# Rank products moved into the next slot, half-width score table for half tiles, and squares and tables moved in their engines' order

## The diff under test

- `rank_rows` for slot i runs in slot i + 1: between its two products when that is full, between the two transposes of its hidden activations when it is half. `y_rows` therefore moves from before `y_sb` is made to after the dot products.
- Half tiles: `y_half` fills all 128 partitions, the 64 rows twice, each copy scaled by one fused operation; a second table holds embeddings 0 to 3 for the lower 64 partitions and 4 to 7 for the upper, so that four dot products do. ScalarE makes two copies out of bank 4 instead of one, with the scale applied, and waits for that scale.
- Scores, norm and id go to a buffer of their own (`y_pay`), which GpSimd copies into the row buffer in a second copy; `hot1` no longer waits for GpSimd's first copy.
- ScalarE squares a slot's rows in the next slot, after the copy of that slot's successor.
- Layer 0's table is built before VectorE leaves the branch of the attention stage. In layer 1's second slot ScalarE copies the next tile before it takes the gate's exponentials. VectorE waits for GpSimd's last copy before the last `y_rows` of layer 0.

```diff
@@ GpSimd, bin_row
                     pool.wait_ge(L.y, i + (1 + FIRST))
                     hold_pool()
                     nc.gpsimd.tensor_copy(y_row[:, 0:DM], y_sb).then_inc(L.yc, 1)
+                    pool.wait_ge(L.row, i + (1 + FIRST))
+                    hold_pool()
+                    nc.gpsimd.tensor_copy(y_row[:, DM:DM + E + 2], y_pay[:, :]).then_inc(L.yp, 1)
                     pool.wait_ge(L.yc, i + (1 + FIRST))
+                    pool.wait_ge(L.yp, i + (1 + FIRST))
                     pool.wait_ge(L.pos, i + (2 + FIRST))
@@ ScalarE
-                def high_sums(i):
-
+                def other_sums(i):
+
+                    act.wait_ge(L.sc, i + (1 + FIRST))
                     act.wait_ge(L.mm2, i + (1 + FIRST))
                     act.wait_ge(L.y, i + FIRST)
-                    nc.scalar.activation(tmp_b[0:UNIT, :], banks[4][UNIT:P, :], ACT.Copy).then_inc(L.yt, 1)
-
-                def squares(i):
-                    act.wait_ge(L.y, i + (1 + FIRST))
-                    act.wait_ge(L.row, i + FIRST)
+                    if n == 0:
+                        nc.scalar.activation(tmp_b[UNIT:P, :], banks[4][0:UNIT, :], ACT.Copy, scale=scale[0:UNIT, :])
+                    nc.scalar.activation(tmp_b[0:UNIT, :], banks[4][UNIT:P, :], ACT.Copy,
+                                         scale=scale[UNIT:P, :]).then_inc(L.yt, 1)
+
+                def squares_before(L, i):
+                    act.wait_ge(L.y, i + FIRST)
+                    act.wait_ge(L.row, i + (FIRST - 1))
                     nc.scalar.activation(y_sq, y_sb, ACT.Square, accum_out=y_norm[:, :]).then_inc(L.sq, 1)
...
                 relu_full(1)
-                gate_exps(1, 1)
+                if n == 0:
+                    gate_exps(1, 1)
+                    squares_before(L, 1)
                 next_copy(2)
+                if n == 1:
+                    gate_exps(1, 1)
...
                     with act.Fori(mid, end) as i:
                         relu_half(i)
                         gate_exps(i, e)
                         next_copy(i + 1)
-                        high_sums(i)
                         if n == 0:
-                            squares(i)
+                            squares_before(L, i)
+                        other_sums(i)
@@ VectorE
-                    chain(V.tensor_tensor(y_sb[0:UNIT, :], banks[4][0:UNIT, :], tmp_b[0:UNIT, :], ALU.add))
-                    V.tensor_scalar(y_sb[0:UNIT, :], y_sb[0:UNIT, :], scale[0:UNIT, :], None, ALU.mult).then_inc(L.y, 1)
+                    rows = P if n == 0 else UNIT
+                    V.scalar_tensor_tensor(out=y_sb[0:rows, :], in0=banks[4][0:rows, :], scalar=scale[0:rows, :],
+                                           in1=tmp_b[0:rows, :], op0=ALU.mult, op1=ALU.add).then_inc(L.y, 1)
@@ VectorE, next_scores
-                    for e in range(E):
-                        t_ = V.tensor_tensor_reduce(dot_out[e], y_sb, emb[:, e * DM:(e + 1) * DM], 1.0, 0.0,
+                    table, scored_here = (emb_two, E // 2) if half else (emb, E)
+                    for e in range(scored_here):
+                        t_ = V.tensor_tensor_reduce(dot_out[e], y_sb, table[:, e * DM:(e + 1) * DM], 1.0, 0.0,
                                                     ALU.mult, ALU.add, dot[:, e:e + 1])
                     chain(t_)
-                    dve.wait_ge(L.yc, i + (1 + FIRST))
-                    neg = y_row[:, DM:DM + E]
+                    y_rows(i)
+                    issue(V.tensor_tensor(pre1[:, :], pre1[:, :], hot1[:, :], ALU.add))
+                    dve.wait_ge(L.yp, i + FIRST)
+                    neg = y_pay[:, 0:E]
@@ VectorE, slot
-                    if n == 0:
-                        y_rows(i)
                     y_of(i)
...
+                    dve.wait_ge(L.yc, end + FIRST)
                     y_rows(end)
@@ TensorE
-                def rank_rows(L, i):
-
-                    pe.wait_ge(L.hot, i + FIRST)
-                    pe.wait_ge(L.pos, i + FIRST)
+                def rank_rows(L, i, back=0):
+
+                    pe.wait_ge(L.hot, i + (FIRST - back))
+                    pe.wait_ge(L.pos, i + (FIRST - back))
...
                     first_full(L, 0, w1, turned=False)
+                    rank_rows(layers[0], end, 1)
                     pe.wait_ge(layers[0].y, end + FIRST)
...
-                    second_full(L, 0, w2, last_ranks, 1)
+                    second_full(L, 0, w2, last_ranks, 2)
...
                         first_full(L, i, w1)
+                        if n == 0:
+                            rank_rows(L, i, 1)
                         second_full(L, i, w2)
-                        if n == 0:
-                            rank_rows(L, i)
                     with pe.Fori(mid, end) as i:
                         first_half(i, w1)
                         h_turn(i, 0)
+                        if n == 0:
+                            rank_rows(L, i, 1)
                         h_turn(i, 1)
                         second_half(i, w2, e)
-                        if n == 0:
-                            rank_rows(L, i)
```

More of the change, by code:

```diff
@@ L155, in attention_moe_moe @@
         tau_c = sb("tau_c", [P, 2])
+        emb_two = x_tok[:, :, :].rearrange("p j c -> p (j c)")[:, 0:E // 2 * DM]
+        s_emb_two = sem("s_emb_two")
         w1_sb = sb("w1_sb", [P, 2 * KC * FF])
@@ L189, in attention_moe_moe @@
         hot1 = sb("hot1", [P, E])
+        y_pay = sb("y_pay", [P, E + 2])
         pre1 = sb("pre1", [P, E])
@@ L202, in attention_moe_moe @@
         s_iota = sem("s_iota")
+        s_tab_fast = sem("s_tab_fast")
+        s_tab_gen = sem("s_tab_gen")
         s_general = sem("s_general")
@@ L552, in __init__ @@
                 self.sq, self.yc, self.hot, self.rank, self.pos = s("sq"), s("yc"), s("hot"), s("rank"), s("pos")
-                self.row = s("row")
+                self.row, self.yp = s("row"), s("yp")
             def credit(self, eng, name):
@@ L559, in credit @@
                     "dve": [self.y, self.sc, self.pos, self.row, self.d, self.hot],
-                    "pool": [self.yc],
+                    "pool": [self.yc, self.yp],
                     "sp": [],
@@ L992, in load_emb, with load_emb_halves @@
                 act.dma_start(emb, expert_emb.rearrange("e d -> (e d)").partition_broadcast(P)).then_inc(s_emb_ld, 16)
+            def load_emb_halves():
+                act.wait_ge(x_binned, 1)
+                for at, es in ((0, slice(0, E // 2)), (UNIT, slice(E // 2, E))):
+                    act.dma_start(emb_two[at:at + UNIT, :],
+                                  expert_emb[es, :].rearrange("e d -> (e d)").partition_broadcast(UNIT))\
+                        .then_inc(s_emb_two, 16)
             def first_copy():
@@ L1097, in _ @@
                     nc.scalar.activation(emb_root, emb_ss, ACT.Sqrt).then_inc(s_emb_rt, 1)
+                    load_emb_halves()
                     fills(range(0, 1))
-                    squares(0)
                 else:
@@ L1102, in _ @@
                     relu_full(0)
+                    squares_before(layers[0], end)
                     act.wait_ge(x_tile[1], EARLY * TILE_DMAS)
@@ L1108, in _ @@
                 relu_full(1)
-                gate_exps(1, 1)
+                if n == 0:
+                    gate_exps(1, 1)
+                    squares_before(L, 1)
                 next_copy(2)
+                if n == 1:
+                    gate_exps(1, 1)
                 act.sem_inc(L.yt, 1)
-                if n == 0:
-                    squares(1)
                 fills(range(1, E // 2))
@@ L1309, in x_turn, with tables @@
                 squares_turned(x_g).then_inc(L.t1, 1)
-            def tables(n, L):
+            def tables(n, L, link):
                 dve.wait_ge(L.counts, 1)
@@ L1357, in experts @@
                 dve.wait_ge(L.table, 1)
-                STEP_LINKS = 13 if n == 0 else 19
+                STEP_LINKS = 14 if n == 0 else 19
                 at, no = 0, 0
@@ L1372, in chain, with gate_weights @@
                     dve.wait_ge(L.link, STEP_LINKS * at + no)
-                def gate_weights(i, e, row):
+                def gate_weights(i, e, row, half):
                     if n == 1:
@@ L1404, in gate_weights @@
                                                      in1=g_tmp4[:, 1:2], op0=ALU.add, op1=ALU.mult))
-                    V.reciprocal(scale[:, :], g_tmp4[:, 2:3]).then_inc(L.sc, 1)
+                    if half:
+                        issue(V.reciprocal(scale[UNIT:P, :], g_tmp4[0:UNIT, 2:3]))
+                        V.reciprocal(scale[0:UNIT, :], g_tmp4[0:UNIT, 2:3]).then_inc(L.sc, 1)
+                    else:
+                        V.reciprocal(scale[:, :], g_tmp4[:, 2:3]).then_inc(L.sc, 1)
                     dve.wait_ge(L.sc, i + (1 + FIRST))
@@ L1440, in y_rows, with next_scores @@
                     V.tensor_tensor(sidx[:, :], r1[:, 0:1], r1[:, 1:2], ALU.add).then_inc(L.pos, 1)
-                def next_scores(i):
```

(45 more changed lines are left out.)

## The computation

```python
x = attn_out.transpose(0, 2, 1, 3).reshape(3072, 512)
# layer 0
e_idx = argmax(x @ w_gate, axis=1)
gate_w = probs[arange(N), e_idx]; eom = 1 / (1 + exp(-(x @ w_output_gate)))
for e in range(8):
    mask = e_idx == e
    h = maximum(x[mask] @ w1[e], 0)              # 512 -> 1024
    out[mask] = gate_w[mask, None] * eom[mask, e, None] * (h @ w2[e])   # 1024 -> 512
# layer 1
xn = x / (norm(x) + 1e-6); en = emb / (norm(emb) + 1e-6)
logits = xn @ en.T / tau
e_idx = argmax(logits, axis=1)
# gate and two products per expert, as above
```

## Baseline

| | |
|---|---|
| time, median of 3 (range) | 1032.52 us (1030.95 to 1033.49) |
| the profiled execution: its time / its span | 1030.28 us / 1028.4 us |
| TensorE busy | 983.0 us, 96% of the span |
| VectorE / ScalarE / GpSimd busy | 663.7 / 341.3 / 190.0 us |
| TensorE's waits for `hot1` ahead of the rank product | 5.9 us in 7 waits |
| VectorE's waits for GpSimd's copy of `y_sb`, slots of layer 0 | 18.2 us in 7 waits, 6.0 the longest |
| mean granted TensorE clock | 0.993 of full |

### One profiled run, no edit

How to read it: one execution, slowest core, us unless ns; L and a number is a source line. 1 busy time by engine, 2 the same in 40 slices (tenths; PEclk the granted TensorE clock), 3 DMA queues, 4 the chain that set the end, 5 groups by cost and what they waited for, 6 DMA issues and landing times.

```text
span 1028.4 us, 25270 instructions
## 1 busy us (share of the span) xinstructions
PE 983.0 (96%) x6666; PEld 688.8 (67%) x6666; DVE 663.7 (65%) x2707; ACT 341.3 (33%) x1087; POOL 190.0 (18%) x406
## 2 busy tenths in 40 slices
PE   4999999999999999999999998999999999999993
PEld 3788888877656757675767675665757665676771
DVE  6788888866887877688677768544454435435332
ACT  3877777744232222222222222012121212112111
POOL 1122222421122111122111132201110111111011
PEclk9999999999999999999999999999999999999997
DMA  9976658765133515151515150456524345211100
GB/s 175 228 177 149 154 144 229 276 246 148 43 112 118 188 43 189 42 187 44 190 40 195 42 201 23 88 194 209 186 82 160 95 137 189 55 32 40 37 20 14
DMA packets 148576, 131.65 MB, mean 128 GB/s; under 512 B 96204, under 2 KB 121100, under 8 KB 146320
## 3 DMA queue, kind: packets, MB, share of 16 engines
q1 hardware_dynamic: 123136, 51.42, 21.8%
q10 hardware_dynamic: 17376, 57.75, 15.3%
q0 software_dynamic: 7984, 21.56, 6.0%
HBM read 102.52 MB, written 26.92 MB: 126 GB/s over the span
## 4 chain that ended last, share of the span: by engine, by line
PE 50%; issue 24%; DMA 12%; POOL 5%; DVE 4%; POOLq 1%; ACT 1%; SPq 0%; ACTq 0%; DVEq 0%
PE bank L1634 13%; PE bank L1644 13%; DMA bins<-q_in,sidx 11%; PE bank L1528 7%; PE bank L1580 5%; PE bank L1619 4%; PE bank L1756 4%; PE bank L1732 3%; POOL q_in L878 3%; POOL pad_p L821 2%; PE bank L1546 1%; DMA bins<-x_tok,sc_i 1%; DMA gates_w<-n_moe_w_output_gate_dram 1%; PE bank L1740 0%; POOL x_g L657 0%
## 5 line engine op out<-in xcount | busy, mean ns | idle before, releaser
L1634 PEld LDWEIGHTS bank<-x_gt,w_sb 128*128 128x128 f32 x1856 | 210.3, 192 | 8.3 <-issue 8.2
L1634 PE MATMUL bank<-x_gt,w_sb 128*128 128x128 f32 x1856 | 214.3, 277 | 0.1
L1644 PE MATMUL bank<-w_sb,h_t 128*128 128x512 f32 x464 | 204.2, 593 | 0.1
L821 POOL TENSOR_TENSOR pad_p<-zeros 128x1 f32<-128x1 f32 x159 | 34.8, 219 | 764.5 <-DVE y_two L1424 229.6
L1644 PEld LDWEIGHTS bank<-w_sb,h_t 128*128 128x128 f32 x464 | 86.2, 191 | 97.1 <-issue 96.6
L1049 ACT ACTIVATE h_t<-bank 128x256 f32<-128x256 f32 x168 | 61.5, 383 | 248.2 <-PE bank L1634 238.2
L1288 DVE STREAM_TRANSPOSE x_st<-x_g 128x512 f32<-128x512 f32 x66 | 73.1, 1108 | 53.1 <-DMA pay<-bins 42.4
L1634 PEld LDWEIGHTS bank<-x_gt,kv 128*128 128x128 f32 x832 | 94.2, 192 | 5.2 <-issue 3.5
L1634 PE MATMUL bank<-x_gt,kv 128*128 128x128 f32 x832 | 95.9, 276 | 0.8 <-ACT x_gt L987 0.8
L1644 PE MATMUL bank<-kv,h_t 128*128 128x512 f32 x208 | 93.4, 602 | 0.0
L1086 ACT ACTIVATE y_two<-y_two 128x512 f32<-128x512 f32 x32 | 20.2, 631 | 189.6 <-DVE y_two L1424 149.7
(11 more groups left out here) (206 smaller groups left out, 1359.5 us busy)
## 6 DMA issues: line engine op xcount, KB each, us to landing
w_sb<-in_moe_w_dram ACTq DMA_DIRECT2D x18, 2048.0 KB, 11.3
kv<-in_moe_w_dram ACTq DMA_DIRECT2D x8, 2048.0 KB, 8.5
x_g<-bins SPq DMA_DIRECT2D x388, 32.0 KB
w_sb<-in_moe_w_dram SPq DMA_DIRECT2D x4, 2048.0 KB, 15.4
q_in<-in_q_dram SPq DMA_DIRECT2D x24, 256.0 KB, 3.8
kv<-in_k_dram SPq DMA_DIRECT2D x24, 256.0 KB, 4.5
kv<-in_v_dram SPq DMA_DIRECT2D x24, 256.0 KB, 3.4
kv<-in_moe_w_dram SPq DMA_DIRECT2D x2, 2048.0 KB, 13.4
```

Source lines behind the costliest of these rows:

```text
L821: return nc.gpsimd.tensor_tensor(pad_p[:, at:at + 1], zeros[:, 0:1], zeros[:, 0:1], ALU.add)
L1634: m_ = T.matmul(banks[k][:, f * P:(f + 1) * P], w1[:, c * FF + at:c * FF + at + P], x_gt[:, c, :], start=(c == 0), stop=(c == KC - 1))
L1644: m_ = T.matmul(banks[4][:, :], h_t[:, c, :], w2[:, c * DM:(c + 1) * DM], start=(c == 0), stop=(c == FC - 1))
```

## Timing with the edit

The edit hardly moved the run time (+0.15%).

The changed kernel took 1033.38 us (median; 1032.02 to 1036.16) against 1032.11 us for the kernel before on the same chips: a ratio of 1.0015, 95% interval 1.0008 to 1.0022. It is slower, by 1.3 us: little, but clear of the noise.

What follows compares the result with a forecast made beforehand. TensorE was taken to bound the kernel, busy for 983.0 of 1028.4 us. The terms -3.5 + 0 + 6 made it about 3 us slower: 1035.5 us, between 1027 and 1042.

Steps and rivals of the forecast that it cites:

- the end of layer 0: Change to layer 1: later early fetch delays last rows, last one-hot, layer 1's table and third tile; 4 to 8 us lost.
- the rank product in half slots: Half slots: rank product, about 0.5 us, eleven times, moves where TensorE partly waits for ScalarE anyway; 3 to 4 us gained.
- the pairs: Three pairs of half slots: TensorE waits 1 to 3 us for bank 4 in place of 2.1; gain about nothing.
- the longer way of `y_sb`: Path through GpSimd: place 7 to 9 us later, `y_sb` free some 13 us after made; in half slots 10 against 8.7.
- the row used: Profile row before the change: from the place in sidx to the end of the next `y_sb` copy, 476.70 to 482.65, 5.9 us.
- the earlier first table of layer 0 releases nothing: Start of layer 0: the table, built earlier, releases nothing that TensorE waited for; no gain counted.
- four dot products fewer end the waits in the pairs: VectorE's half slot: four dot products fewer, some 2.5 us, end TensorE's waits in three pairs, about 6 us.
- 3.5 us were counted for the slots of layer 0: Layer 0's slots: the sum's -3.5 us, from the rank product's 3 to 4 us, with the pairs at 0.

## Review

### Why the prediction was right on the whole, and what it had wrong

The kernel became 1.3 us slower, 1033.38 against 1032.11 us (ratio 1.0015, interval 1.0008 to 1.0022), where 1035.5 us, 3 us slower, was forecast. Direction and range were right. The cause is a gain that was given back in two places. In the profiled executions the slots of layer 0 lasted 10.0 us less. The first slots, held up by the load of a second table, lasted 6.4 us more, and the change of layer 6.8 us more. The sign came out right by luck: the forecast left that load out, and with the load put elsewhere the same change made the kernel faster, 1028.96 us, 0.9972 of the kernel before.

**Right: the end of layer 0.** It was said that the scatter, which now waits for a place known only after the dot products, starts GpSimd's early fetch for layer 1 later, that this delays the last rows, the last one-hot and the table, and that 4 to 8 us are lost. Measured 6.8 us: the scatter ahead of the fetch landed at 615.91 instead of 609.45, 6.5 us later where 8 was said, and TensorE waited 3.82 us in the last half slot and ran its product in 6.15 instead of 3.65 us. The places were not all those that were named: the waits for the one-hot (1.2 and 1.0 us before) and for the third tile (0.8 us) are gone, and a second wait for `y_sb`, 2.04 us, came in layer 1, with a slow product behind it. With the fetch cut from ten transfers to two, which leaves stale rows in layer 1's first two tiles, the wait of 3.82 us was gone and the kernel took 1030.58 us; with layer 1's table built ahead of the last place it took 1031.55 us, the wait of 2.04 us was gone, and that of 3.82 us (3.24 there) stayed. No single wait is the end's loss: each one removed let another come up. The two changes together were not tried, so how much of the end they would give back stays open.

**Right, but sized too low: the rank product in half slots.** Said: 3 to 4 us for eleven of them, since TensorE partly waits there anyway. The seven half slots that are not the second of a pair and not the last one fell from 62.2 to 57.0 us together, 5.2 us, some 0.75 us each; a single one now lasts as long as half slots that have no rank product (8.17 and 8.18 us).

**Mis-sized: the pairs.** The prediction set their gain to about nothing: the longer way of `y_sb` (VectorE's buffer, which GpSimd must copy before it is free) would make TensorE wait 1 to 3 us in a pair, in place of 2.1 us. The three second half slots fell from 32.1 to 27.0 us, a gain of 5.1 us, with waits of 0.94, 0.17 and 1.28 us. At 0.75 us each, some 2.2 us of the gain is the rank product's (an estimate), and the rest, some 2.9 us, is the shorter waits. The step that was off is the time at which `y_sb` is free, 13 us after it is made: it was 10.9, 10.8 and 11.9 us. The place was to come 7 to 9 us later and came 5.9 us after `y_sb` was made, and the way from the place to the end of GpSimd's copy, 5.9 us in the row used, was 5.0, 4.9 and 6.1 us. Some 0.5 us of that way is the copy itself: the row was taken from a stretch in which VectorE was working, and in the changed kernel VectorE stands waiting for the copy, which then takes 0.60 instead of 1.09 us. The Trainium skill, page "SBUF — State Buffer", section "SBUF: two separate sides", says that GpSimd and a VectorE operation with two inputs in the on-chip memory hold one pair of ports by turns, each for a whole instruction. The trace agrees: a copy beside the dot products took 1.08 us, and the dot product that overlapped it 1.09 instead of 0.69 us.

Part of the gain in the pairs hangs on the late start. With the table's load in a quiet place, or with no second table, TensorE came to the first pair earlier and waited there some 1.6 us for ScalarE, whose copy out of bank 4 now waits for VectorE, and 0.9 us for `y_sb`: the second half slot lasted 10.7 us, as before the change. In this pair, then, what was forecast for all three came true.

**Missed: the table's load.** The sum had a line for the dot products that the second table saves, and none for bringing that table in. It is 1 MB, issued by ScalarE just ahead of the first fill of a bin (a transfer of empty rows), for which SyncE's load of the third tile waits. That delayed the tile in two steps of about the same size. The fill was issued later, 11.3 us after the start of slot 0's second product instead of 8.1 with the loads moved behind the fills: the table lies in the buffer from which GpSimd still scattered rows, ScalarE's program waits for those scatters first, and then issues two loads. And 7.4 us went by from the fill's issue to SyncE's first transfer, instead of 4.0. TensorE lost 6.00 us, and its next product took 8.96 instead of 7.4 us. The loads alone, put into the old kernel and read by nobody, made it 1037.68 us, 6.1 us slower. Issued behind the fills they held up the fourth tile instead and nothing was won (1033.52 us); issued 20 us later, when no tile was waited for, the changed kernel took 1028.96 us, 0.9972 of the kernel before (0.9957 to 0.9986). So the change as made is slower because of where one load stands: 4.4 us lie between the two places. The Trainium skill, page "DMA: Bandwidth & Descriptors", section "Queues, rings and completion order", says that the descriptors of one issuing engine are consumed in ring order on each transfer engine; that fits the 3.4 us that the fill took longer behind 1 MB. The run with the loads behind the fills, 1033.52 us, shows that it is not the order alone: beside the loads, the fourth tile was turned 12.6 us after its first transfer was issued; in the changed kernel it was 8.3 us.

**Said, and true: the earlier first table of layer 0 releases nothing.** It was written at 232.62 instead of 235.02, but VectorE's pause on leaving the branch (5.16 us before, 5.32 now) then came after it instead of before, and the third tile waited for the fill.

**What the four dot products are worth.** With eight in every slot and no second table the kernel took 1032.97 us, 4.0 us more than with the table loaded in the quiet place. In the profiled executions, which are 6.1 us apart, some 2.5 us of that lie in the slots behind the pairs and 2.8 us at the end. It was said that four dot products fewer end the waits in the pairs. They do not: with eight, no wait for a one-hot is left in a pair, and the three second half slots last 28.3 us, with four 28.6. The rest of the change, the rank product's new place above all, brought 5.9 of the 8.4 us that the slots of layer 0 gain over the kernel before; what its other parts give apart from that place was not tried.

The forecast total was near by luck, because two errors cancelled: 3.5 us were counted for the slots of layer 0 and 10.0 measured, and 6.4 us were left out at the start.

### What to carry to other kernels

Write a line in the sum for every transfer that a change adds, not only for the work that it saves: which queue it stands in, which buffer it must wait for, what is issued behind it, and who waits for that. When an operation moves later in a chain, follow the buffer that it holds to the end of the stage: an even stretch with slack hides the longer way, and the place where the stages change pays for it. A duration taken from a busy stretch of two engines that disturb each other is too long for a stretch in which one of them waits.

### What the runs showed of the hardware

After a wait TensorE's clock sometimes fell. Two stretches of the changed kernel, by windows (length, then busy us and count of TensorE, its weight load, VectorE, ScalarE and GpSimd, then the granted clock, the share of the DMA engines, GB/s):

```profile
255.28:264.10 8.82, 8.82 (x65) 8.82 (x66) 1.51 (x2) 1.15 (x3) 0.00 (x0) 0.81 0.39 80
625.50:631.70 6.20, 6.15 (x17) 1.71 (x17) 5.88 (x25) 0.68 (x3) 0.09 (x1) 0.59 0.00 0
```

Behind the wait of 6.00 us the granted clock was 0.81 of full over the next product, behind that of 3.82 us 0.59 over the next, which is near the lower of its two levels (1.2 of 2.4 GHz). The wait of 6.00 us cost 1.5 us more in this way, the one of 3.82 us another 2.5 us, more than half of the wait itself. It is not the same each time: behind 2.04 us the product took 8.83 us in the changed kernel, and behind 2.02 us in the run with the loads behind the fills it took 7.13 us, at the full clock.

The lower clock also shows in the whole. In all 22 executions of the changed kernel the mean granted clock was 0.985 to 0.990 of full, in the 44 of the kernel before that ran beside the experiments 0.991 to 0.994. With the table loaded in the quiet place it was 0.991 to 0.993 in six of ten executions, which took 1026.74 to 1030.18 us, and 0.987 to 0.989 in the other four, which took 1029.18 to 1032.96 us.
